# Local attention taken in groups of two units: one maximum, one sum and one split for each group

**Profiler page.** How to read it: one execution, slowest core, us unless ns; L and a number is a source line. 1 busy time by engine, 2 the same in 40 slices (tenths; PEclk the granted TensorE clock), 3 DMA queues, 4 the chain that set the end, 5 groups by cost and what they waited for, 6 DMA issues and landing times.

```text
span 433.8 us, 8342 instructions
## 1 busy us (share of the span) xinstructions
PE 424.6 (98%) x3222; PEld 362.5 (84%) x3222; DVE 288.8 (67%) x518; ACT 226.9 (52%) x581; POOL 144.6 (33%) x162
## 2 busy tenths in 40 slices
PE   8889999999999999999999999999999999999997
PEld 3669996887777899778877988898998899889885
DVE  5974469875497546876867875767665875565353
ACT  7994577773279746777846452444443323324120
POOL 5999826100247320002293574323112022200000
PEclk9999999999999999999999999999999999999999
DMA  8974460000880400000231013113213252301103
GB/s 293 362 239 116 152 239 2 2 2 0 293 310 16 158 2 1 2 0 2 69 113 64 2 48 98 48 50 97 58 40 97 95 176 71 97 0 50 48 2 145
DMA packets 14799, 39.66 MB, mean 91 GB/s; under 512 B 1656, under 2 KB 3368, under 8 KB 14760
## 3 DMA queue, kind: packets, MB, share of 16 engines
q1 hardware_dynamic: 14328, 38.60, 26.6%
q10 hardware_dynamic: 432, 0.52, 0.3%
HBM read 33.56 MB, written 4.72 MB: 88 GB/s over the span
## 4 chain that ended last, share of the span: by engine, by line
PE 88%; DMA 3%; ACT 3%; POOL 2%; SPq 1%; issue 1%; DVE 0%; DVEq 0%
PE ps_s L780 35%; PE ps_o L780 19%; PE ps_x L780 15%; PE ps_t L780 11%; PE ps_t L958 4%; ACT PA L1209 2%; DMA VW<-in_vw 2%; DMA raw<-in_wv 1%; PE ps_t L852 1%; POOL PA L617 1%; PE ps_x L975 1%; POOL wv_l L636 1%; ACT PTA L1243 0%; PE ps_s L1049 0%; PE ps_x L1049 0%
## 5 line engine op out<-in xcount | busy, mean ns | idle before, releaser
L1461 ACT ACTIVATE HID_h<-HID_raw 128x384 fp32r<-128x384 f32 x48 | 25.1, 525 | 72.3 <-DVE HID_raw L1819 31.9
L723 POOL TENSOR_TENSOR W_raw<-W_raw 128x256 f32<-128x256 f32 x11 | 11.5, 1049 | 98.1 <-DMA W_raw<-in_ch 88.1
L780 PE MATMUL ps_s<-C_h,HID_l 128*128 128x512 f32 x96 | 37.8, 393 | 0.0
L780 PE MATMUL ps_s<-C_l,HID_h 128*128 128x512 f32 x96 | 37.7, 393 | 0.0
L780 PE MATMUL ps_s<-C_h,HID_h 128*128 128x512 f32 x96 | 37.6, 392 | 0.0
L1209 ACT ACTIVATE PA<-ps_s,nmaxA 128x120 f32<-128x120 f32 x96 | 34.1, 406 | 6.3 <-DVE nmaxA L1482 6.1
L1575 DVE TENSOR_REDUCE nmaxM<-ps_s 128x1 f32<-128x640 f32 (+5 forms) x28 | 26.7, 955 | 12.4 <-PE ps_s L780 12.3
L1808 DVE SCALAR_TENSOR_TENSOR HID_l<-HID_raw,HID_h 128x384 fp32r<-128x384 f32 x48 | 28.0, 588 | 10.4 <-ACT HID_h L1461 8.1
L780 PE MATMUL ps_o<-V_h,W_h 128*128 128x384 f32 x96 | 32.8, 342 | 0.1
L1281 ACT ACTIVATE PM<-ps_s,nmaxM 128x128 f32<-128x128 f32 (+5 forms) x48 | 30.1, 634 | 5.3 <-DVE nmaxM L1575 5.0
L780 PE MATMUL ps_o<-V_h,W_l 128*128 128x384 f32 x96 | 32.4, 337 | 0.0
(11 more groups left out here) (255 smaller groups left out, 1243.1 us busy)
## 6 DMA issues: line engine op xcount, KB each, us to landing
VW<-in_vw SPq DMA_DIRECT2D x12, 512.0 KB, 7.3
W_raw<-in_ch SPq DMA_DIRECT2D x12, 512.0 KB, 3.6
C_raw<-in_ch SPq DMA_DIRECT2D x12, 512.0 KB, 3.9
VT<-in_vT SPq DMA_DIRECT2D x8, 384.0 KB, 7.2
out_x<-US SPq DMA_DIRECT2D x11, 256.0 KB, 2.3
QT<-in_qT SPq DMA_DIRECT2D x7, 384.0 KB, 6.8
KP<-in_kT SPq DMA_DIRECT2D x6, 384.0 KB, 7.0
raw<-in_tok SPq DMA_DIRECT2D x4, 384.0 KB, 3.2
```

Of the source, the lines that this page charges most:

```text
L723: pool.tensor_tensor(W[S3], W[A11], W[A21], ALU.subtract).then_inc(w_sum, 1)
L780: return pe.matmul(out, lhsT, rhs, start=start, stop=stop)
L1461: act.activation(*own(s, n, half), ACT.Relu).then_inc(g_hi, 1)
```

**Old kernel.**

| | before |
|---|---|
| time, median of 3 runs | 435.7 us (435.7 to 440.4) |
| profiled execution's own span | 433.8 us |
| TensorE matmul busy | 424.6 us (98%) |
| VectorE busy | 288.8 us (67%) |
| ScalarE busy | 226.9 us (52%) |
| GpSimd busy | 144.6 us (33%) |
| granted TensorE clock | full in all 40 slices |

**Computes.**

```python
def _attn_ref(q, k, v):                       # (2, 8 heads, 768, 64)
    block, window = (32, 16)
    k_sum = k.reshape(B, H, nb, block, D).max(axis=3)
    v_sum = v.reshape(B, H, nb, block, D).mean(axis=3)
    scores_l = scale * np.matmul(q, k.transpose(0, 1, 3, 2))
    mask_l = np.abs(pos[:, None] - pos[None, :]) < window
    scores_s = scale * np.einsum('bhsd,bhnd->bhsn', q, k_sum) + np.log(block)
    scores_all = np.concatenate([np.where(mask_l, scores_l, -1e9), scores_s], axis=-1)
    a = np.exp(scores_all - np.max(scores_all, axis=-1, keepdims=True))
    a = a / (np.sum(a, axis=-1, keepdims=True) + 1e-09)
    return np.matmul(a, np.concatenate([v, v_sum], axis=2))

def reference(...):
    x = _attn_ref(q, k, v)      # heads side by side: (2, 768, 512)
    x = _moe_ref(x, ...)        # gate, 4 experts of causal attention over x, top 2
    return _moe2_ref(x, ...)    # token mixing, then a channel network of width 1536
```

**Modification.** Two units are one group (the first batch begins with two groups of one unit). The scores of a group share one pair of banks, side by side, under one set of mask matmuls. One instruction takes the maximum of a group, one the sum, one the reciprocal, and one each the high and the low part of its two results. At a step k, counted in groups, TensorE now takes the scores of k, the values of k-3 and the transposes of k-2, in this order. Transposed weights are copied by ScalarE for every second unit in the first batch and every fourth in the second; before it was every second in both. The low part of the value weights moves from GpSimd (four pieces between normalisations) to one VectorE instruction behind the last group. Four units of the second batch are scored inside the token mixing, where it was three.

```diff
@@ -64,8 +64,8 @@
 COLUMNS_AT = (12, 14)
 TURN_ORDER = [j for k in sorted(TURNS) for j, _ in TURNS[k]]
 COLUMN_ORDER = [i + n * GT for i in range(GT) for n in range(2)]
-SCORES_BEFORE = (2, 3, 5)
-MEANS_BEFORE = 4
+SCORES_BEFORE = (2, 4)
+MEANS_BEFORE = 5
 
 
 def bf16s(low, high):
...
@@ -91,19 +91,22 @@
 NV = 4
 N_WARM = 11
 
-WARM_BEHIND = (0, 6, 3)
+WARM_BEHIND = (0, 6)
 NUS = 3
 
 NPA = 4
 PAD_S = S + 2 * WINDOW
 
-KEYS_AT = {4: 3}
-FILLED_AT = (3, 4)
-SUMS_AT = (6, 7)
-
-MEANS_AT = 8
-
-PACED = (5, 5, 7, 7, 8, 8)
+
+GROUPS = [[(0,), (1,)] + [(u, u + 1) for u in range(2, NU, 2)], [(u, u + 1) for u in range(0, NU, 2)]]
+GROUPS_UNTIL = [sum(len(g) for g in GROUPS[:b]) for b in range(B + 1)]
+GROUP_AT = [[next(i for i, us in enumerate(groups) if u in us) for u in range(NU)] for groups in GROUPS]
+
+KEYS_AT = {3: 3}
+FILLED_AT = ((2, 3), (2, 2))
+SUMS_AT = 5
+
+PACED = (5, 5)
 
 CHUNK_WQ, N_EARLY = 1, 5
 
...
@@ -416,6 +419,22 @@
 
             return b * NU // 2 + u // 2 + 1
 
+        def grouped(b, u):
+
+            return GROUPS_UNTIL[b] + GROUP_AT[b][u] + 1
+
+        def x_of(units):
+
+            return ps_ox[:, units[0] % 2:units[-1] % 2 + 1, 0:2 * P]
+
+        def score_banks(b, g):
+
+            return ps_s[(len(GROUPS[b]) + g) % 2]
+
+        def turned_by_scalar(b, u):
+
+            return u % 2 == 0 if b == 0 else u % 4 == 0
+
         def u_row(g, j):
             return US0[:, j, :] if g == 0 else US1[j][:, :]
 
...
@@ -613,29 +632,21 @@
                 pool.tensor_tensor(lo_ap, src, hi_ap.bitcast(F32), ALU.subtract).then_inc(c_lo, 1)
 
             def normalise(b, u):
-                pool.wait_ge(a_den, b * (2 * NU) + (2 * u + 2))
+                pool.wait_ge(a_den, 2 * grouped(b, u))
                 pool.tensor_tensor(PA[:, u % NPA, :, :], PA[:, u % NPA, :, :],
-                                   denA[:, u % 2, 1, :].unsqueeze(2).broadcast_to([P, 4, KC]), ALU.mult).then_inc(a_norm, 1)
+                                   denA[:, 1, u % NPA, :].unsqueeze(2).broadcast_to([P, 4, KC]), ALU.mult).then_inc(a_norm, 1)
 
             def split_step(i):
...
+                if i == 1:
+                    last.then_inc(c_hi, 1)
 
             def key_window(b, r, i):
 
...
...
-                        pe.wait_ge(a_kwin0, j + 1)
-                        pe.wait_ge(*((a_kfirst, 1) if j == 0 else (a_kfill0, 1)))
-                    for half in range(2):
-                        w = 2 * t + half
-                        for r in range(2):
-                            rows = slice(r * D, (r + 1) * D)
-                            last = mm(ps_s[u % 2][half * HALF:(half + 1) * HALF, r, j * KC:(j + 1) * KC],
-                                      QT[rows, q, t, j, half * HALF:(half + 1) * HALF],
-                                      KW[rows, pair, w, :], False, j == 1)
+                        if first == end:
+                            masks = mask_m[rows, first, :].unsqueeze(1).broadcast_to([HALF, 2 * len(units), KC])
+                        else:
+                            masks = mask_m[rows, first:end + 1, :].unsqueeze(2).broadcast_to([HALF, 2, 2, KC])
+                        mm(banks[half * HALF:(half + 1) * HALF, r, 0:len(units) * 2 * KC], ident_b[rows, rows],
+                           masks, True, False)
+                for i, u in enumerate(units):
+                    t, q = u % TQ, u // TQ
+                    if t == 0 and b + q > 0:
+                        pe.wait_ge(*((a_kfill, 2) if b == 1 and q == 0 else (a_kfill0, 2 * (b + q) + 1)))
...
...
@@ -1063,24 +1081,28 @@
 
             def sequence(b, more):
 
-                for k in range(3, NU + 4):
-                    if k < NU:
+                n = len(GROUPS[b])
+                for k in range(2, n + 3):
+                    if k < n:
                         a_scores(b, k)
-
-                    if k <= NU + 2:
-                        a_transpose(b, k - 3)
-                    if k == MEANS_AT:
+                    if k == GROUP_AT[b][TQ] + 2:
                         a_second_means(b)
-                    if b == 0 and k == 3:
+                    if k >= 3:
+                        for u in GROUPS[b][k - 3]:
+                            a_values(b, u)
+                    if k == n + 1:
+                        m_value(b, 1)
+                    if k <= n + 1:
+                        for u in GROUPS[b][k - 2]:
+                            a_transpose(b, u)
+                    if b == 0 and k == 2:
                         a_first_means(b)
-                    if k == NU:
+                    if k == n:
                         m_value(b, 0)
-                    if k >= 4:
-                        a_values(b, k - 4)
-                    if NU <= k <= NU + 1:
-                        m_value(b, k - NU + 1)
-                    if k > NU:
-                        m_project(b, k - NU - 1)
+                    if k == n + 1:
+                        m_value(b, 2)
+                for g in range(3):
+                    m_project(b, g)
                 m_project(b, 3)
                 for t in range(TQ // 2, TQ):
                     m_value(b, t)
...
@@ -1202,14 +1224,19 @@
         @block.scalar
         def _(act):
             def a_exps(b, u):
-                act.wait_ge(a_max, b * NU + (u + 1))
+                g = GROUP_AT[b][u]
+                i = GROUPS[b][g].index(u)
+                if i == 0:
+                    act.wait_ge(a_max, grouped(b, u))
                 if u >= NPA:
                     act.wait_ge(a_t, b * NU + (u - NPA + 1))
                 for j in range(4):
-                    last = act.activation(PA[:, u % NPA, j, :], ps_s[u % 2][:, j % 2, (j // 2) * KC:(j // 2 + 1) * KC],
-                                          ACT.Exp, bias=nmaxA[:, u % 4, j:j + 1],
-                                          accum_out=sumA[:, u % 4, j, 0:1])
-                last.then_inc(a_exp, 1)
+                    first, slot = (2 * i + j // 2) * KC, u % NPA * 4 + j
+                    last = act.activation(PA[:, u % NPA, j, :], score_banks(b, g)[:, j % 2, first:first + KC],
+                                          ACT.Exp, bias=nmaxA[:, slot:slot + 1],
+                                          accum_out=sumA[:, u % NPA, j, 0:1])
+                if u == GROUPS[b][g][-1]:
+                    last.then_inc(a_exp, 1)
 
             def first_windows(i, pairs=range(2)):
                 for r in pairs:
...
@@ -1240,13 +1267,15 @@
                 act.wait_ge(a_t, b * NU + (u + 1))
                 if u >= 2:
                     act.wait_ge(a_av, b * NU + (u - 1))
-                act.activation(PTA[:, 0, :, :].rearrange("p j q -> p (j q)"), ps_t[0:KC, 0, :], ACT.Copy).then_inc(a_pt0, 1)
-
-            def a_x_hi(b, u):
-                t, q = u % TQ, u // TQ
-                act.wait_ge(a_av, b * NU + (u + 1))
-                act.activation(XT_h[:, 2 * q:2 * q + 2, t * P:(t + 1) * P],
-                               x_bank[u % 2][:, 0:2 * P].rearrange("p (k s) -> p k s", k=2), ACT.Copy).then_inc(a_xh, 1)
+                act.activation(PTA[:, u % 2, :, :].rearrange("p j q -> p (j q)"), ps_t[0:KC, u % 2, :],
+                               ACT.Copy).then_inc(a_pt1 if u % 2 else a_pt0, 1)
+
+            def a_x_hi(b, g):
+                units = GROUPS[b][g]
+                t, q, n = units[0] % TQ, units[0] // TQ, len(units)
+                act.wait_ge(a_av, b * NU + (units[-1] + 1))
+                act.activation(XT_h[:, 2 * q:2 * q + 2, t * P:(t + n) * P].rearrange("p k (u s) -> p k u s", u=n),
+                               x_of(units).rearrange("p u (k s) -> p k u s", k=2), ACT.Copy).then_inc(a_xh, 1)
 
             def m_project_hi(b, g):
 
...
@@ -1354,28 +1383,32 @@
                     column_raw(0, j, turn_bank[x])
 
             def sequence(b, more):
-                for k in range(2, NU + 4):
-                    if 5 <= k <= NU:
-                        a_x_hi(b, k - 5)
-                    if k == MEANS_AT:
+                n = len(GROUPS[b])
+                for k in range(2, n + 3):
+                    if k == GROUP_AT[b][TQ] + 2:
                         a_second_means(b)
-                    if 3 <= k <= NU + 2 and (k - 3) % 2 == 0:
-                        a_to_sbuf(b, k - 3)
-                    if b == 0 and k == 3:
+                    if k >= 3:
+                        a_x_hi(b, k - 3)
+                    if k == n + 1:
+                        m_value(b, 1)
+                    if k < n:
+                        a_exps(b, GROUPS[b][k][0])
+                    if k <= n + 1:
+                        for u in GROUPS[b][k - 2]:
+                            if turned_by_scalar(b, u):
+                                a_to_sbuf(b, u)
+                    if b == 0 and k == 2:
                         a_first_means(b)
-                    if k < NU:
-                        a_exps(b, k)
-                    if b == 0 and k == NU:
+                    if k < n:
```

(170 more changed lines are left out.)

55 lines of the change are left out of this document (21 added, 34 removed).

**Effect.** Slower: a run takes 1.5% more time than it did.

The changed kernel takes 443.9 us (median of 6 runs, 441.8 to 444.7) against 436.5 us for the kernel before on the same chip: 1.0147 times as long, 95% interval 1.0114 to 1.018, which is some 6.4 us, or 7.4 between the medians. The profiled execution has a span of 442.7 us, where that of before had 433.8.

A forecast was written before the change was run, and what follows sets the result against it. The prediction saw TensorE and ScalarE nearly level where the change acts. Losses of 2 + 1.25 - 1 and 2 - 1 us make 3.3, less 2 for overrating: about 1.3 us slower, 437.0 us, range 433.0 to 440.0.

The forecast's parts named there:

- a first value projection would come later against the last exponentials: End of the stage, both batches: splitting units 6 and 7 behind ScalarE's last exponentials delays the projection some 2 us against them.
- The duration of the weight split: First batch, VectorE: the low part of the value weights, 1040 columns, adds 1.25 us ahead of the projection.
- the last exponential would come about 1 us earlier in each batch: ScalarE, both batches: its last exponential should come about 1 us earlier, counted as a gain in each.
- The gaps: TensorE idle time between units, estimated 3 us over two batches; the change closes perhaps 2 us, already part of earlier exponentials.
- the 2 us taken off for what I overrate: Whole kernel: another 2 us subtracted from the 3.3 us summed loss for overrating, leaving about 1.3 us slower.
- the new order for an advantage: TensorE's order scores, values, transposes gives the normalisation more time, helping to close perhaps 2 us of gaps.

**Why the prediction was right about the side and wrong about the size.**

The forecast was 437.0 us, 1.3 us slower than before, in a range of 433.0 to 440.0. Measured were 443.9 us, 7.4 us slower.

**The main cause.** The kernel became 7.4 us slower because, in the first batch, work of several engines came to stand in program order behind single late events. The largest is one load: the scores of unit 9 need the last queries, which land at 24.56 us, and a group of two is handed on whole, with the values and transposes of earlier units queued behind it. TensorE waited 2.94 us, ScalarE 3.98 us, and the last exponentials ended at 36.8 us instead of 32.1. With that load moved ahead, and nothing else, they ended at 32.5 us and the kernel took 441.8 us; with the load still earlier it took 441.1. With the two splits of weights moved too it took 439.1 us, so three moves of position give back 4.7 of 7.4 us. None of them changes the grouping. A part of the loss comes with the waits and not in them: executions of the changed kernel with a lowered TensorE clock took about 2 us longer than those without.

**That a first value projection would come later against the last exponentials: right.** The prediction had it some 2 us later in each batch, and 1.25 us more in the first, where VectorE splits the value weights. It came 3.5 us later in the first batch (from 0.7 us ahead to 2.8 behind) and 2.5 in the second; at the first key projection 3.3 and 1.8 us of it were left. The duration of the weight split was 1.44 us. One neighbour was missed: moving this split alone gave nothing (443.3 us). The 2.0 us split of the query weights stood behind it, ahead of a copy that TensorE needs, and in that trace a clock of 0.71 to 0.87 from 32 to 40 us held the query weights back as well. With the load of the queries moved, moving both splits gave 2.7 us (441.8 to 439.1).

**That the last exponential would come about 1 us earlier in each batch: this is the step that failed.** In the second batch it held (0.8 us earlier, beside the shift from the first), though no run isolates why. In the first batch they came 4.7 us later. I counted the instructions that merging takes away and the order of TensorE's steps, and did not ask of each unit in a group when its own data land. The kernel before issues the same load at about the same time (17.73 us against 18.67), has it some 1.6 us sooner, at about 23, and starts unit 9's scores at 24.25, but by then it has done the transposes of six units and the values of five. In the changed order it had done those of four and two when it stood ready for unit 9 at 21.67, and even a landing at 23 would have made it wait. A deeper distance between scores and values uses up the slack that had hidden a late load.

**The gaps, and the 2 us taken off for what I overrate.** The 2 us that closing gaps should give were counted as the earlier exponentials, and fell with them in the first batch. The other 2 us had no ground. Without them, my own terms sum to 3.3 us lost; put 4.7 us late for 1 us early in the first batch, and they sum to 9.0, against 8.9 us between the two traces. That these agree so closely is partly luck, as the traced execution was the slowest of six. The range, up to 440.0 us, left no room for a term of the wrong sign.

**Order against grouping.** The prediction took the new order for an advantage, since normalisation gets more time. With all groups of one unit and the new order kept, the kernel took 460.6 us; with pairs it takes 443.9, and the kernel before has single units in the old order at 436.5. So the order, with its other moves and with two units instead of three scored ahead of the second batch, costs 24 us on single units, and pairing gives 16.7 of them back. The traces suggest the reason, which no run isolates as a whole, and a clock down to 0.50 (16 to 20 us) adds to it in the trace of the single units. The order puts producer and consumer into the same step on each engine: values, transposes, a copy on VectorE, the maximum behind it, the exponentials, ScalarE's copy and the next values make one chain, which took 4.74 us for two units even with the results split one step later, against about 3.8 of TensorE's own work. That later split gave 4.6 us of the 24 back (456.0 us), so the split alone is not it. With pairs a step is twice as long, and in the second batch the transposes of successive groups start 3.7 to 4.6 us apart, about the pace of the kernel before.

**What stays open.** With all three moves 2.7 us are left (439.1 against 436.4). The two traces are 3.5 us apart, and their marks put 2.6 of these in the first batch and about 1 in the second, both behind the last exponentials. In the first batch TensorE ran there at a clock of 0.62 (32 to 36 us), and its values and transposes took 1.3 us longer than at 1.00, so up to half of the 2.6 us is the clock, by estimate. For the rest, where values and transposes of two units stand ahead of the first value projection, no run shows the cause by removing it: taking the last pair as single units cost 2.3 us more (441.4).

**A second price of a wait: the clock.** After the stall the trace of the changed kernel shows a granted clock of 0.60 from 24 to 28 us, where TensorE had been busy 1.52 of the 4 us before. The values and transposes there took 2.03 and 1.45 us, against 1.20 and 1.09 later at 1.00. With the load moved the stall was gone, but the clock fell to 0.53 from 32 to 36 us, behind a stretch at 2.04 of 4 us, and 12 matmuls took 2.97 us where they take 1.68 at the higher level of 2.4 GHz. About as much lies between exponentials that ended 4.3 us earlier and a traced execution that was 3.1 us shorter (439.6 against 442.7); the medians are 2.0 us apart. A low busy share did not always lower the clock: in the changed kernel TensorE was busy 1.73 of the 4 us from 32 to 36, and the next stretch ran at 1.00. The Trainium skill, in "TensorE: Matmul & The Clock Gate", section "HAM oscillation — how this bites in real kernels", describes the same course, a wait for a transfer after which the next matmuls start at the lower rate. For the stall of the changed kernel the trace agrees, with 0.60 behind the wait for the queries. The fall with the load moved came behind a wait of 1.96 us for ScalarE, not for a transfer.

**What to carry to other kernels.**

When units are handed on in groups, each group is as late as the latest of its inputs, and everything queued behind it in program order is late with it: list, for each unit of a group, when its loads land, before counting the instructions saved. Order and group size go together: in-order engines that take each other's results within the same step need a step long enough for the whole round, and the same order that costs little with pairs costs 24 us with single units. If one move takes a wait away and the time stays, look at the next instruction on the same engine before the theory is dropped: here the single move of the value weights gave 0, the load alone 2.0, and with the second split moved too the three gave 4.7 us. Look also at the granted clock in the stretch where the gain should be: a wait taken away can come back as slower matmuls.

**What the runs showed of the hardware.**

One merged instruction costs less than two: a maximum over 960 columns took 1.16 us against 0.65 for 480, and a high part of 512 columns on ScalarE 0.60 against 0.38 to 0.40 for 256 where nothing overlapped it. A stretch in which TensorE was busy for 1.52 or 2.04 of 4 us was followed, in the changed kernel and in the one with the queries moved, by one at a granted clock of 0.60 and 0.53, and the matmuls in it paid for it again; one at 1.73 of 4 us in the changed kernel was followed by 1.00. Moving a 384 KB load from 18.7 to 8.6 us went along with a clock of 0.61 from 8 to 12 us and with exponentials of unit 2 that started 1.8 us later, of which 1.35 us stood ahead of the scores. Moving it to 14.9 us did neither (clock 1.00, unit 2 at 12.5 us, as with the change alone). No run shows why the first did.
